# Two stages of routed experts: the section tests nested, and the tile count kept in a register

## The chip, the cores and the metric

One core of a Trainium2 chip runs the whole kernel in one launch. The time is the device time in microseconds of that execution. The engines named here are TensorE (PE; its weight loads are PEld), VectorE (DVE), ScalarE (ACT), GpSimd (POOL) and SyncE (SP). Each has a sequencer of its own that walks its own program, loads registers, takes branches and hands work to the engine; a q behind an engine's name in a row (DVEq) is such work of the sequencer.

## What is computed

A long convolution over 2 x 11456 rows of 128 numbers (done with transforms), and behind it two mixtures of experts, one after the other, over the 22912 rows that it gives. Each has 8 experts of 128 x 1024 and 1024 x 128. Cut to what matters:

```python
x = (x * y).reshape(B * S, D)                       # y: the long convolution
logits = x @ w_gate + modality_bias[modality_id]    # first mixture
e_idx = np.argmax(logits, axis=1)
for e in range(E):
    mask = e_idx == e
    if not mask.any():
        continue
    h = np.maximum(x[mask] @ w1[e], 0.0)
    out[mask] = gate_w[mask, None] * (h @ w2[e])
logits = xn @ en.T / tau                            # second mixture, xn and en of unit length
...                                                 # same loop over its own w1 and w2
```

`w_gate` is large in these inputs (its numbers are multiplied by 200), so that the first mixture sends its rows to three experts only: 22094, 7 and 811 rows. The second spreads them over all eight.

## The kernel before

The program has four parts in order: the convolution, the first routing (which rows go to which expert), the first mixture (`routed_experts`) and the second (`last_experts`). In a mixture, rows are worked through in tiles of 512 of one expert. The first has 44 + 1 + 2 = 47 tiles, the second 48, of which two of the largest expert (the lead) stand ahead of the loops.

Which experts have rows is known only on the chip. A plan of integers in SBUF holds, by slot, where each slot's tiles end: `ends[s]` to `ends[s + 1]` are the tiles of slot s, and used experts take the first slots, so that all empty slots stand behind the filled ones. Every engine loads the nine ends into registers (`limit`, line 1498) and then walks `sections` (lines 1501 to 1510): for each of the 8 slots a test (line 1504) whether the slot has tiles, and inside it a loop (line 1508) over them, with the engine's own share of a tile as its body. The eight bodies are laid down in the program one behind the other. Behind the sections each engine loads the number of tiles once more (`total`, line 1514) and goes on with what is left of the stage.

The order at the seam between the two mixtures is this. PE, behind its last body, turns the last tile's output back into rows (`send_back`, line 1677). ACT squares and copies them (lines 1761 and 1765), POOL takes the root (line 1978), and DVE makes the scale, the logits and the choice of expert (lines 1868 to 773). DVE, behind its last body, first runs `choose_lead` (lines 859 to 877), which finds the expert with most rows for the second mixture. SP waits for it (line 2099), loads two registers and issues the fetch of the first 512 rows and of the lead's weights (lines 2091, 2084 and 2086). ACT and DVE split the weights into a high and a low part (lines 2238 and 2273), and then PE begins the second mixture (its products stand in a helper, lines 1519 to 1523). DVE's order is choose_lead, the choice for the last tile, the split of the weights, the places of the last tile's rows (to line 804); POOL's is the last tile's four sends (line 1957), then two memsets and four sends that write nothing (line 2387) whose landing DVE waits for in the second mixture (line 2308).

Of the kernel before, what the change touches and what calls it, by code (L numbers as in the profile page):

```python
# [20 lines left out]
N = B * S  # L21
NE = 8
# [23 lines left out]
T = 512  # L46
# [4 lines left out]
MAXT = 64  # L51
# [795 lines left out]
ENDS = 0  # L847
# [647 lines left out]

def limit(eng, plan, s):

    return eng.value_load(plan[0:1, ENDS + s:ENDS + s + 1], min_val=0, max_val=MAXT)


def sections(eng, ends, enter, body):

    for s in range(NE):
        with eng.If(ends[s] < ends[s + 1]):
            if enter:
                enter(s, s % 2, ends[s], ends[s + 1])
            if body:
                with eng.Fori(ends[s], ends[s + 1]) as g:
                    body(g, s % 2, s, ends[s])


def total(eng, plan):

    return eng.value_load(plan[0:1, ENDS + NE:ENDS + NE + 1], min_val=N // T, max_val=MAXT)


def products(nc, pe, o, hi, lo, m_hi, m_lo, start, stop, rest):
# [8 lines left out]
def routed_experts(ctx, nc, io, k, work, block, routed, src, dst):  # L1526
# [6 lines left out]
    plan = k.plans[0]  # L1533
# [70 lines left out]
    first = First()  # L1604
# [3 lines left out]
    @block.sync  # L1608
    def _(sp):
        def load_weights(s):  # L1610
            e = sp.value_load(plan[0:1, EXPERTS + s:EXPERTS + s + 1], min_val=0, max_val=NE - 1)
            sp.dma_start(w_raw[:, 0, :], io["moe_w1"][bass.ds(e, 1)].rearrange("e d f -> d (e f)")
                         ).then_inc(w_in[0], 16)
            sp.dma_start(w_raw[:, 1, :], io["moe_w2"][bass.ds(e, 1)].rearrange("e p f -> p (e f)")
                         ).then_inc(w_in[1], 16)

        def load_at(g):

            sp.wait_ge(x_in, g * XN)
            at_g = sp.snap(sp.to_reg(g * TA), min_val=0, max_val=NHI - TA)  # L1620
            sp.dma_start(at[:], k.where[:, bass.ds(at_g, TA)]).then_inc(at_in, 16)

        sp.wait_ge(emb_zeroed, 1)
        sp.dma_start(emb[0:NE, :], io["expert_emb"]).then_inc(setup_in, 16)
        sp.dma_start(itau[:], io["tau"].to_broadcast([128, 1])).then_inc(setup_in, 16)
        sp.wait_ge(routed.planned, 1)
        load_weights(0)
        sp.wait_ge(routed.found, 2)
        sp.dma_start(at[:], k.where[:, TA:2 * TA]).then_inc(at_in, 16)

        ends = [limit(sp, plan, s) for s in range(NE + 1)]
        def enter(s, q, start, end):

            if s + 1 < NE:
                with sp.If(end < ends[s + 2]):
                    sp.wait_ge(w_ready, s * 2 + 2)
                    load_weights(s + 1)
            with sp.Fori(start, end) as g:
                load_at(g + 2)

        sections(sp, ends, enter, None)
        first.sync_total = total(sp, plan)

    @block.tensor
    def _(pe):
        pe.wait_ge(routed.planned, 1)
        ends = [limit(pe, plan, s) for s in range(NE + 1)]
        pe.sem_inc(xt_done, 1)
        pe.sem_inc(dn_done, HC)
        def turn(n):  # L1650

            pe.wait_ge(x_in, n * XN)
            for a in range(TA):
                mm = nc.tensor.transpose(px[:, a * 128:(a + 1) * 128], x[:, a, 0:D], k.identity[:])
            mm.then_inc(xt_done, 1)

        def up(g, q, c):

            pe.wait_ge(hlo_done, g * HC + (HC + c - 3))
            w = slice(c * 128, (c + 1) * 128)  # L1660
            products(nc, pe, ph[c % 4][:], w_hi[q][:, 0, w], w_lo[q][:, 0, w], x_hi[:], x_lo[:], True, True,
                     (xlo_done, g + 1) if c == 0 else None).then_inc(up_done, 1)

        def down(g, q, c):

            pe.wait_ge(hhi_done, g * HC + (c + 1))
            w = slice(c * 128, (c + 1) * 128)
            products(nc, pe, po[:], w_hi[q][:, 1, w], w_lo[q][:, 1, w], h_hi[c][:], h_lo[c][:], c == 0, c == HC - 1,
                     (hlo_done, g * HC + (HC + c + 1))).then_inc(dn_done, 1)

        def send_back(g):

            pe.wait_ge(ot_done, g + 1)
            pe.wait_ge(o_done, g + 1)
            pe.wait_ge(placed, g + 1)
            for a in range(TA):
                mm = nc.tensor.matmul(pgroups[:, a // 2, a % 2, :], oT[:, a * 128:(a + 1) * 128], to_rows[:],  # L1677
                                      start=True, stop=True)
            mm.then_inc(back_done, 1)

        def send_rank(g):

            pe.wait_ge(oh_done, g + 1)
            pe.wait_ge(o_done, g + 2)
            r.rank(nc, k, prank).then_inc(rank_done, 1)

        turn(1)
        pe.wait_ge(emb_unit, 1)
        nc.tensor.transpose(pback[:, 0, 0:128], emb[:], k.identity[:]).then_inc(emb_turned, 1)
        pe.wait_ge(emb_ready, 1)  # L1690

        def body(g, q, s, start):
            pe.wait_ge(w_ready, s * 2 + 1)
            pe.wait_ge(xhi_done, g + 1)
            for c in range(4):
                up(g, q, c)
            send_back(g)
            turn(g + 2)
            pe.wait_ge(w_ready, s * 2 + 2)
            down(g, q, 0)  # L1700
            for c in range(4, HC):
                up(g, q, c)
                down(g, q, c - 3)
            down(g, q, HC - 3)
            send_rank(g)
            down(g, q, HC - 2)
            down(g, q, HC - 1)

        sections(pe, ends, None, body)
        g = total(pe, plan)  # L1710
        send_back(g)
        first.tensor_total = g
        first.send_rank = lambda: send_rank(g)

    @block.scalar
    def _(act):
# [4 lines left out]
        act.sem_inc(ot_done, 1)  # L1721
        act.sem_inc(out_done, 1)
        act.wait_ge(routed.planned, 1)
        ends = [limit(act, plan, s) for s in range(NE + 1)]

        def split(n, q, m):

# [78 lines left out]
            nc.scalar.activation(oT[:], po[:], ACT.Copy).then_inc(ot_done, 1)  # L1806

        sections(act, ends, enter, body)
        g = total(act, plan)
        rows(g)  # L1810
        first.exponentials = lambda: exponentials(g)
        first.copy_out = lambda: copy_out(g)
# [2 lines left out]
    def _(dve):  # L1815
        ch = Chain(dve, chain)
        dve.wait_ge(zeroed, 7)
        ends = [limit(dve, plan, s) for s in range(NE + 1)]
        dve.sem_inc(o_done, 1)
        dve.sem_inc(hlo_done, HC)  # L1820
        dve.sem_inc(placed, 1)
# [108 lines left out]
            assert ch.n == KB, ch.n  # L1930

        sections(dve, ends, enter, body)
        g = total(dve, plan)
        ch = Chain(dve, chain, g * KB + K0)
        choose_lead(nc, ch, k, headed)
        factor(g, ch)
# [14 lines left out]
    def _(pool):  # L1951
# [43 lines left out]
        pool.wait_ge(emb_sq, 1)  # L1995
        nc.gpsimd.tensor_tensor(out=emb_ss[:], in0=emb_ss[:], in1=half[:, 0:1], op=ALU.pow).then_inc(emb_root, 1)
        pool.wait_ge(routed.planned, 1)
        ends = [limit(pool, plan, s) for s in range(NE + 1)]
        pool.wait_ge(at_in, 16)
        pool.wait_ge(x_free, 1)  # L2000
        gather_by(at)
# [10 lines left out]
            send(TA - 1, TA)  # L2012

        sections(pool, ends, None, body)
        g = total(pool, plan)
        pool.wait_ge(placed, g + 2)
        pool.wait_ge(out_done, g + 2)
        pool.sem_inc(issued, 1)
# [13 lines left out]
def last_experts(ctx, nc, io, k, work, block, first, src, dst):  # L2032
# [4 lines left out]
    plan = k.plans[1]  # L2037
# [43 lines left out]
    def _(sp):  # L2081
# [11 lines left out]
        def load_x(g, row):  # L2093

            sp.wait_ge(x_free, g)
            fetch_x(row)
# [17 lines left out]
        sp.sem_inc(led_sent, 1)  # L2114
        fetch_x(rows[2])
        sp.wait_ge(first.planned, 1)
        ends = [limit(sp, plan, s) for s in range(NE + 1)]
        sp.wait_ge(padded, 16 * NE)
        sp.wait_ge(first.sent, first.sync_total * (16 * TA) + 2 * 16 * TA)
        sp.sem_inc(all_sent, 1)  # L2120
# [13 lines left out]
                    load_x(g + 1, sp.snap(sp.to_reg(g * T + (next_row + T)), min_val=0, max_val=HEIGHT - T))  # L2134

        sections(sp, ends, enter, None)
        g = total(sp, plan)
        load_x(g, sp.value_load(plan[0:1, FIRSTS:FIRSTS + 1], min_val=0, max_val=HEIGHT - T))

    @block.tensor  # L2140
    def _(pe):
# [63 lines left out]
        ends = []  # L2205
# [1 line left out]
        body(1, 0, None, 0, False, True)  # L2207
        assert len(ends) == NE + 1
        sections(pe, ends, None, body)
        send_back(total(pe, plan))  # L2210

    @block.scalar
    def _(act):
# [53 lines left out]
    def _(dve):  # L2267
# [81 lines left out]
        ends = []  # L2349
# [18 lines left out]
            carry(g, Chain(dve, chain, g))  # L2368

        sections(dve, ends, None, body)  # L2370
        g = total(dve, plan)
        dve.wait_ge(back_done, g + 1)
        dve.wait_ge(sent, g * (16 * TA))
        nc.vector.tensor_copy(idx[:], meta_b[:, :, 0])
# [4 lines left out]
    @block.gpsimd  # L2379
    def _(pool):  # L2380
        last_row = pool.to_reg(N - 1)
        nc.gpsimd.memset(idx[:], BIG).then_inc(zeroed, 1)
        nc.gpsimd.memset(o[:], 0.0).then_inc(zeroed, 1)

        def send_piece(a):

            pool.indirect_dma_start(dst, bass.IndirectOffsetOnAxis(ap=idx[:, a:a + 1].bitcast(U32), axis=0),  # L2387
                                    o[:, a, :], None, bounds_check=last_row, oob_is_err=False
                                    ).then_inc(sent, 16)

        def send():

            for a in range(TA):
                send_piece(a)

        pool.wait_ge(zeroed, 2)
        send()
        pool.wait_ge(o_done, 3)
        send()
        pool.wait_ge(first.planned, 1)  # L2400

        def body(g, q, s, start):
            pool.wait_ge(o_done, g + 2)
            pool.sem_inc(issued, 1)
            send()

        ends = [limit(pool, plan, s) for s in range(NE + 1)]
        sections(pool, ends, None, body)
        g = total(pool, plan)
        first.landed()  # L2410
        for a in range(TA):
            pool.wait_ge(ended, a + 1)
            send_piece(a)
        pool.wait_ge(sent, g * (16 * TA) + 16 * TA)
        pool.sem_inc(issued, 1)
# [72 lines left out]
```

## Time and profile before

| | us |
|---|---|
| median of 3 runs | 1894.79 |
| lowest and highest | 1892.52, 1897.39 |
| the profiled execution | 1898.27 |
| its span | 1896.4 |
| PE busy in the span | 1813.2 (96%) |
| DVE busy | 1463.5 (77%) |
| ACT busy | 1172.2 (62%) |
| POOL busy | 917.4 (48%) |

The span runs from the first to the last instruction of the profiled execution, and the times in all rows count from its start. The first mixture's products run from 691 us and the second's from 1310 us. The page does not count branches and register loads as busy; an engine whose sequencer is occupied with them appears idle, and the wait is put down to "issue". One view does show them: that of a single source line.

### The profile page before, as it was taken

To read this page: it belongs to the slowest core of one execution; us is meant where nothing else is said; L and a number is where in the kernel's file an instruction comes from. 1 tells how busy PE (TensorE), PEld (TensorE's weight loads), DVE (VectorE), ACT (ScalarE), POOL (GpSimd) and SP (SyncE) were. 2 spreads that over 40 slices of the span, in tenths; PEclk is the share of its full clock that TensorE was granted. 3 is DMA by queue.
4 is the path that set the end of the run, shared out by engine and by line. 5 is a ranking of instruction groups with operands and counts; after the bars stand their busy time and mean duration, and the time that the engine had idled before them with its cause. 6 is when DMAs were issued, how large, how long until landed. Compare 5 with 4: busy or idle time off the path is not lost.

```text
span 1896.4 us, 36286 instructions
## 1 busy us (share of the span) xinstructions
PE 1813.2 (96%) x9866; PEld 1442.0 (76%) x9866; DVE 1463.5 (77%) x3283; ACT 1172.2 (62%) x2459; POOL 917.4 (48%) x888
## 2 busy tenths in 40 slices
PE   8999999999989759999999999997999999999998
PEld 5777676776758748888888888785788888888886
DVE  4757999999997767777777777775677777777776
ACT  1786555455534437777777777774566666666665
POOL 1446555554550037777776777774333333233333
PEclk9999999999989869999999999998999999999999
DMA  2003455556866621111111111225211121121221
GB/s 92 1 1 90 104 123 122 125 122 146 179 126 115 128 73 41 47 49 46 47 47 48 47 47 47 47 63 98 67 45 45 45 64 45 43 87 46 86 63 59
DMA packets 233673, 138.29 MB, mean 73 GB/s; under 512 B 142328, under 2 KB 221378, under 8 KB 233458
## 3 DMA queue, kind: packets, MB, share of 16 engines
q1 hardware_dynamic: 211634, 97.46, 22.3%
q0 software_dynamic: 21952, 39.76, 7.7%
q8 instruction: 44, 0.72, 0.2%
q14 instruction: 43, 0.35, 0.1%
HBM read 96.19 MB, written 43.09 MB: 73 GB/s over the span
## 4 chain that ended last, share of the span: by engine, by line
PE 67%; DVE 22%; issue 6%; DMA 2%; POOL 2%; ACT 1%; DVEq 0%; SPq 0%; POOLq 0%; ACTq 0%
PE ps L1519 17%; PE ps L1523 17%; PE ps L1520 17%; DVE POOLED L567 6%; DVE ps L576 3%; PE ps L405 3%; PE ps L418 3%; DVE POOLED L612 2%; DVE POOLED L583 2%; PE ps L1677 2%; DVE POOLED L602 2%; DVE POOLED L600 2%; PE ps L1164 2%; PE ps L380 1%; PE ps L2149 1%
## 5 line engine op out<-in xcount | busy, mean ns | idle before, releaser
L2387 POOL DMA_INDIRECT out<-moe_o,moe_idx x196 | 191.9, 979 | 383.2 <-DVE moe_o L2310 329.8
L2300 DVE SCALAR_TENSOR_TENSOR moe_h_lo<-ps,moe_h_hi 128x512 fp32r<-128x512 f32 x384 | 260.1, 689 | 120.4 <-ACT moe_h_hi L2234 113.3
L1519 PE MATMUL ps<-moe_x_hi,moe_w_hi 128*128 128x512 f32 x760 | 308.1, 405 | 3.2 <-ACT moe_to_rows L1791 1.2
L1519 PE MATMUL ps<-moe_h_hi,moe_w_hi 128*128 128x512 f32 x760 | 305.7, 402 | 0.5 <-ACT moe_h_hi L1753 0.5
L1523 PE MATMUL ps<-moe_h_lo,moe_w_hi 128*128 128x512 f32 x760 | 298.5, 393 | 4.2 <-DVE moe_h_lo L2300 3.0
L2234 ACT ACTIVATE moe_h_hi<-ps 128x512 fp32r<-128x512 f32 x384 | 229.6, 598 | 112.8 <-PE ps L1523 104.6
L1523 PE MATMUL ps<-moe_x_lo,moe_w_hi 128*128 128x512 f32 x760 | 299.2, 394 | 0.0
L1520 PE MATMUL ps<-moe_x_hi,moe_w_lo 128*128 128x512 f32 x760 | 298.1, 392 | 0.0
L1520 PE MATMUL ps<-moe_h_hi,moe_w_lo 128*128 128x512 f32 x760 | 296.8, 391 | 0.0
L1855 DVE SCALAR_TENSOR_TENSOR moe_h_lo<-ps,moe_h_hi 128x512 fp32r<-128x512 f32 x376 | 257.2, 690 | 34.5 <-ACT moe_h_hi L1753 28.7
L1753 ACT ACTIVATE moe_h_hi<-ps 128x512 fp32r<-128x512 f32 x376 | 225.3, 605 | 80.9 <-PE ps L1523 66.8
L1957 POOL DMA_INDIRECT rows<-moe_out,moe_r_idx x196 | 199.8, 1019 | 93.2 <-DVE moe_r_idx L804 47.3
L1964 POOL DMA_INDIRECT moe_x<-attention,moe_at x192 | 194.8, 1015 | 63.9 <-issue 58.0
L405 PEld LDWEIGHTS ps<-dft_rows_sb,scratch 107*119 107x119 f32 x1536 | 174.0, 188 | 20.8 <-issue 20.8
L405 PE MATMUL ps<-dft_rows_sb,scratch 107*119 107x108 f32 x1536 | 179.5, 271 | 7.4 <-DVE scratch L535 5.5
L1523 PEld LDWEIGHTS ps<-moe_h_lo,moe_w_hi 128*128 128x128 f32 x760 | 142.8, 188 | 39.8 <-DVE moe_h_lo L2300 4.5
L1519 PEld LDWEIGHTS ps<-moe_x_hi,moe_w_hi 128*128 128x128 f32 x760 | 144.1, 190 | 33.0 <-issue 4.6
L1523 PEld LDWEIGHTS ps<-moe_x_lo,moe_w_hi 128*128 128x128 f32 x760 | 143.8, 189 | 31.1
L1520 PEld LDWEIGHTS ps<-moe_h_hi,moe_w_lo 128*128 128x128 f32 x760 | 143.3, 189 | 27.7
L1520 PEld LDWEIGHTS ps<-moe_x_hi,moe_w_lo 128*128 128x128 f32 x760 | 144.4, 190 | 26.3
L1519 PEld LDWEIGHTS ps<-moe_h_hi,moe_w_hi 128*128 128x128 f32 x760 | 143.0, 188 | 27.3 <-ACT moe_h_hi L1753 0.7
L418 PE MATMUL ps<-scratch,dft_cols_sb 119*109 119x432 f32 x384 | 156.9, 531 | 2.1 <-DVE POOLED L567 2.1
(249 smaller groups left out, 3194.7 us busy)
## 6 DMA issues: line engine op xcount, KB each, us to landing
moe_x<-rows SPq DMA_DIRECT2D x49, 260.0 KB, 2.8
X<-in_x SPq DMA_DIRECT2D x64, 192.5 KB, 5.1
V<-in_v SPq DMA_DIRECT2D x64, 192.5 KB, 4.2
XF<-in_xf SPq DMA_DIRECT2D x64, 192.5 KB, 2.5
moe_w_raw<-in_moe_w SPq DMA_DIRECT2D x24, 512.0 KB, 4.3
SPEC<-attention SPq DMA_DIRECT2D x23, 512.0 KB, 7.5
attention<-POOLED SPq DMA_DIRECT2D x48, 220.0 KB
rows<-moe_out,moe_r_idx POOLq DMA_INDIRECT x196
```

What stands on the lines that cost most here:

```text
L405: mm = nc.tensor.matmul(p[0:KW, a, c * 2 * H1:(c + 1) * 2 * H1], W[g % 2][0:N1, a, c, 0:KW], dft_rows[0:N1, :], start=True, stop=True)
L418: mm = nc.tensor.matmul(p[0:N2, x, 0:F4], dft_cols[0:KW, x * N2:(x + 1) * N2], A[g % 2][0:KW, :, :, x, :].rearrange("p a c f -> p (a c) f" ...
L1519: nc.tensor.matmul(o, hi, m_hi, start=start, stop=False)
L1520: nc.tensor.matmul(o, lo, m_hi, start=False, stop=False)
L1523: return nc.tensor.matmul(o, hi, m_lo, start=False, stop=stop)
L1753: nc.scalar.activation(h_hi[c][:], ph[c % 4][:], ACT.Relu).then_inc(hhi_done, 1)
L1855: nc.vector.scalar_tensor_tensor(out=h_lo[c][:], in0=ph[c % 4][:], scalar=0.0, in1=h_hi[c][:].bitcast(F32), op0=ALU.max, op1=ALU.subtract) ...
L1957: pool.indirect_dma_start(dst, bass.IndirectOffsetOnAxis(ap=idx[:, a:a + 1].bitcast(U32), axis=0), out[:, a, 0:ROW], None, bounds_check=la ...
L1964: pool.indirect_dma_start(x[:, a, :], None, src, bass.IndirectOffsetOnAxis(ap=index[:, a:a + 1].bitcast(U32), axis=0), bounds_check=NB * 1 ...
L2234: nc.scalar.activation(h_hi[c][:], ph[c % 4][:], ACT.Relu).then_inc(hhi_done, 1)
L2300: nc.vector.scalar_tensor_tensor(out=h_lo[c][:], in0=ph[c % 4][:], scalar=0.0, in1=h_hi[c][:].bitcast(F32), op0=ALU.max, op1=ALU.subtract) ...
L2387: pool.indirect_dma_start(dst, bass.IndirectOffsetOnAxis(ap=idx[:, a:a + 1].bitcast(U32), axis=0), o[:, a, :], None, bounds_check=last_row ...
```

## The change

`sections` opens its tests inside one another, so that the test of slot s stands inside the block of slot s - 1, and a false one leaves all the blocks that are open. The test of slot 0 is dropped. `total` is dropped too: the last of the nine ends, which every engine holds already, is used for it.

```diff
 def limit(eng, plan, s):
 
-    return eng.value_load(plan[0:1, ENDS + s:ENDS + s + 1], min_val=0, max_val=MAXT)
+    least = N // T if s == NE else 0
+    return eng.value_load(plan[0:1, ENDS + s:ENDS + s + 1], min_val=least, max_val=MAXT)
+
+
+def limits(eng, plan):
+
+    return [limit(eng, plan, s) for s in range(NE + 1)]
 
 
 def sections(eng, ends, enter, body):
 
-    for s in range(NE):
-        with eng.If(ends[s] < ends[s + 1]):
+    with ExitStack() as nest:
+        for s in range(NE):
+            if s:
+                nest.enter_context(eng.If(ends[s] < ends[s + 1]))
             if enter:
                 enter(s, s % 2, ends[s], ends[s + 1])
             if body:
                 with eng.Fori(ends[s], ends[s + 1]) as g:
                     body(g, s % 2, s, ends[s])
-
-
-def total(eng, plan):
-
-    return eng.value_load(plan[0:1, ENDS + NE:ENDS + NE + 1], min_val=N // T, max_val=MAXT)
...
         sections(dve, ends, enter, body)
-        g = total(dve, plan)
+        g = ends[NE]
```

The last three lines stand for the same edit on every engine of both mixtures.

The instructions on DVE between slot 2's body and slot 3's, in the first mixture, before (lines 1907 and 1508 there are the test for a further slot's weights and the loop):

```order
L1850 COPY moe_meta_a<-moe_meta_c 128x8
L1508 REGISTER_ALU
L1508 COMPARE_AND_BRANCH
L1504 UNCONDITIONAL_BRANCH
L1504 COMPARE_AND_BRANCH
L1907 COMPARE_AND_BRANCH
L1833 TENSOR_TENSOR moe_w_lo<-moe_w_raw,moe_w_hi 128x1024 x2
L1907 UNCONDITIONAL_BRANCH
L1508 UNCONDITIONAL_BRANCH
L1508 ISA
```

and after (line numbers are three to eight higher):

```order
L1853 COPY moe_meta_a<-moe_meta_c 128x8
L1516 REGISTER_ALU
L1516 COMPARE_AND_BRANCH
L1512 COMPARE_AND_BRANCH
L1910 COMPARE_AND_BRANCH
L1836 TENSOR_TENSOR moe_w_lo<-moe_w_raw,moe_w_hi 128x1024 x2
L1910 UNCONDITIONAL_BRANCH
L1516 UNCONDITIONAL_BRANCH
L1516 ISA
```

The unconditional branch between the slots is gone; the test of the next slot stands directly behind the loop, once. Here its false way leads to the end of all slots.

The instructions on PE at the end of the last slot of the first mixture, and on into the second, before:

```order
L1523 MATMUL ps<-moe_h_lo,moe_w_hi 128x512
L1508 REGISTER_ALU
L1508 COMPARE_AND_BRANCH
L1504 UNCONDITIONAL_BRANCH
L1514 TENSOR_LOAD SPEC
L1514 ISA x2
L1673 REGISTER_ALU
L1677 MATMUL ps<-moe_to_rows,moe_oT 128x136 x4
L2140 UNCONDITIONAL_BRANCH
L2174 REGISTER_ALU
```

and after:

```order
L1526 MATMUL ps<-moe_h_lo,moe_w_hi 128x512
L1516 REGISTER_ALU
L1516 COMPARE_AND_BRANCH
L1509 UNCONDITIONAL_BRANCH
L1676 REGISTER_ALU
L1680 MATMUL ps<-moe_to_rows,moe_oT 128x136 x4
L2143 UNCONDITIONAL_BRANCH
L2177 REGISTER_ALU
```

The load of the count and its two register operations are gone between the last slot and line 1677 (now 1680). On DVE the same three are gone ahead of line 859.

## Rows read from the trace of the kernel before

**Rows 1.** Waits from 1290 to 1335 us: engine, line, releaser: total us, times, longest.

```profile
PE ps L1677 <- issue: 9.3, 1, 9.3
...
DVE SPEC L859 <- issue: 8.2, 1, 8.2
...
PE ps L1523 <- DVE moe_h_lo L2300: 2.5, 1, 2.5
```

**Rows 2.** Windows of the stages: length, then busy us (count) by engine, clock, DMA.

```profile
700.00:1290.00 590.00, 586.34 (x3017) 483.44 (x3016) 424.03 (x1355) 432.49 (x1221) 425.95 (x419) 1.00 0.18 47
1340.00:1888.00 548.00, 547.22 (x2583) 451.19 (x2581) 426.18 (x786) 366.00 (x646) 180.19 (x184) 1.00 0.20 59
```

**Rows 3.** Line 1504 (section tests), 1291 to 1302 us: count, ns min/median/max, starts.

```profile
L1504 PEldq COMPARE_BRANCH  x5: 219/351/4827, 1291.9 to 1301.3; - x5
L1504 ACTq COMPARE_BRANCH  x5: 45/45/45, 1293.4 to 1298.2; - x5
L1504 DVEq COMPARE_BRANCH  x5: 56/56/56, 1293.5 to 1298.4; - x5
```

**Rows 4.** Line 1504 again, tests on PE that overlap 1297 to 1301 us.

```profile
L1504 PEldq COMPARE_BRANCH  x2: 3747/4287/4827, 1292.6 to 1297.5; - x2
```

**Rows 5.** Chain that ended last, from 1291 us: start us, us, what.

```profile
1293.53 0.52 issue
...
1294.31 3.90 issue
...
1298.45 2.60 issue
1301.05 0.31 DVEq L1514
...
1301.70 0.17 DVE SPEC L859
...
1305.20 3.85 DMA moe_w_raw<-in_moe_w
1309.07 0.64 ACT moe_w_hi L2238
1309.73 0.69 DVE moe_w_lo L2273
```

**Rows 6.** DMA queues in one loop, 700 to 1250 us: packets, MB, share.

```profile
q0 software_dynamic: 13799, 25.23, 17.0%
q1 hardware_dynamic: 6441, 0.52, 0.9%
```

**Rows 7.** DMA queues around the seam, 1290 to 1312 us.

```profile
q8 instruction: 3, 0.05, 1.3%
q14 instruction: 7, 0.06, 0.9%
```

**Rows 8.** Timeline of PE at the seam: start us, us, instruction, idle before it.

```profile
1292.86 0.40 PE L1523 MATMUL ps<-moe_h_lo,moe_w_hi 128*128 128x512 f32 x1
1302.52 2.15 PE L1677 MATMUL ps<-moe_to_rows,moe_oT 128*128 128x136 f32 x8 [9.26 <-issue]
...
1310.48 0.79 PE L1519 MATMUL ps<-moe_x_hi,moe_w_hi 128*128 128x512 f32 x1 [0.43 <-DVE moe_w_lo L2273]
```

**Rows 9.** Timeline of DVE, end of the last tile's choice of expert.

```profile
1309.43 0.19 DVE L773 TENSOR_TENSOR moe_r_oh<-SPEC,moe_r_km 128x32 bf16<-128x32 f32 x1
```

**Rows 10.** Chain that ended last, 1312 to 1336 us.

```profile
1323.96 7.62 DMA out<-moe_o,moe_idx
...
1334.40 0.49 PE ps L1519
```

**Rows 11.** Window behind PE's wait for that DMA.

```profile
1335.10:1338.30 3.20, 3.20 (x11) 2.56 (x10) 0.69 (x1) 0.60 (x1) 1.95 (x2) 0.50 0.19 64
```

**Rows 12.** Waits of PE at the program's end, 1880 to 1897 us.

```profile
PE ps L2171 <- ACT moe_oT L2257: 0.8, 1, 0.8
```

**Rows 13.** Timeline of PE at the first turn of the first loop.

```profile
710.63 0.49 PE L1519 MATMUL ps<-moe_x_hi,moe_w_hi 128*128 128x512 f32 x1 [0.17 <-issue]
```

More of the change, by code:

```diff
@@ L1629, in _ @@
         sp.dma_start(at[:], k.where[:, TA:2 * TA]).then_inc(at_in, 16)
-        ends = [limit(sp, plan, s) for s in range(NE + 1)]
+        ends = limits(sp, plan)
         def enter(s, q, start, end):
@@ L1641, in _ @@
         sections(sp, ends, enter, None)
-        first.sync_total = total(sp, plan)
+        first.sync_total = ends[NE]
     @block.tensor
@@ L1646, in _ @@
         pe.wait_ge(routed.planned, 1)
-        ends = [limit(pe, plan, s) for s in range(NE + 1)]
+        ends = limits(pe, plan)
         pe.sem_inc(xt_done, 1)
@@ L1709, in _ @@
         sections(pe, ends, None, body)
-        g = total(pe, plan)
+        g = ends[NE]
         send_back(g)
@@ L1723, in _ @@
         act.wait_ge(routed.planned, 1)
-        ends = [limit(act, plan, s) for s in range(NE + 1)]
+        ends = limits(act, plan)
         def split(n, q, m):
@@ L1808, in _ @@
         sections(act, ends, enter, body)
-        g = total(act, plan)
+        g = ends[NE]
         rows(g)
@@ L1817, in _ @@
         dve.wait_ge(zeroed, 7)
-        ends = [limit(dve, plan, s) for s in range(NE + 1)]
+        ends = limits(dve, plan)
         dve.sem_inc(o_done, 1)
@@ L1932, in _ @@
         sections(dve, ends, enter, body)
-        g = total(dve, plan)
+        g = ends[NE]
         ch = Chain(dve, chain, g * KB + K0)
@@ L1997, in _ @@
         pool.wait_ge(routed.planned, 1)
-        ends = [limit(pool, plan, s) for s in range(NE + 1)]
+        ends = limits(pool, plan)
         pool.wait_ge(at_in, 16)
@@ L2014, in _ @@
         sections(pool, ends, None, body)
-        g = total(pool, plan)
+        g = ends[NE]
         pool.wait_ge(placed, g + 2)
@@ L2116, in _ @@
         sp.wait_ge(first.planned, 1)
-        ends = [limit(sp, plan, s) for s in range(NE + 1)]
+        ends = limits(sp, plan)
         sp.wait_ge(padded, 16 * NE)
@@ L2136, in _ @@
         sections(sp, ends, enter, None)
-        g = total(sp, plan)
+        g = ends[NE]
         load_x(g, sp.value_load(plan[0:1, FIRSTS:FIRSTS + 1], min_val=0, max_val=HEIGHT - T))
@@ L2209, in _ @@
         sections(pe, ends, None, body)
-        send_back(total(pe, plan))
+        send_back(ends[NE])
     @block.scalar
@@ L2370, in _ @@
         sections(dve, ends, None, body)
-        g = total(dve, plan)
+        g = ends[NE]
         dve.wait_ge(back_done, g + 1)
@@ L2405, in body @@
             send()
-        ends = [limit(pool, plan, s) for s in range(NE + 1)]
+        ends = limits(pool, plan)
         sections(pool, ends, None, body)
-        g = total(pool, plan)
+        g = ends[NE]
         first.landed()
```

## The prediction

> **What bounds the kernel now.** I read the tenths of the span first, then the waits, then the chain that ended last, and then the branches themselves. The two expert stages are bound by TensorE: from 700 to 1290 us it is busy for 586.34 of 590.00 us, and from 1340 to 1888 us for 547.22 of 548.00 [rows 2]. Nothing done in a loop can be won there by taking registers or branches away. What is left is the seam between the stages. There PE waits 9.3 us before line 1677 and DVE 8.2 us before line 859, both put down to "issue", that is, to nothing but the engine's own sequencer [rows 1]. The timeline agrees: PE's last product starts at 1292.86 and the next matmul at 1302.52, after 9.26 idle [rows 8].
>
> The branches of line 1504 say what the sequencers do in that hole. Between 1291 and 1302 us PE, ACT and DVE each run five of them [rows 3]. There are eight slots, so three were filled and slots 3 to 7 are empty: the first stage skips five sections, one after the other. On PE two of the five took 4.83 and 3.75 us [rows 4], though a cheap one takes 0.22 [rows 3]. On DVE the instruction itself is 0.06 long and the cost stands behind it, as "issue" of 0.52, 3.90 and 2.60 us [rows 5]. In the same stretch the instruction queues moved 3 and 7 packets [rows 7], and in the 550 us of one loop they moved none, for they have no row there [rows 6]. So a skip costs next to nothing while its target is already held, and a fetch when it isn't. That is this trace's reading, and it is the mechanism on which the forecast rests.
>
> The Trainium skill ("Runtime: NRT & Kernel Launch", section on instruction fetch mechanics) says that instructions are prefetched in sequence only and that a taken branch out of the held window waits for a DMA fetch. By that rule one long jump waits for one fetch and then finds the rest coming in by itself; it would give the forecast below. The trace agrees as far as near skips being cheap and two in five dear; no run yet shows a jump over five sections at once.
>
> **Which wait ends last at the seam.** The chain that ended last goes through DVE, not PE [rows 5]: the skips until 1301.05, the load of the count, line 859 at 1301.70 (choose_lead, which finds the first expert of the second stage), then SyncE's loads and the weights' DMA from 1305.20 to 1309.05, ACT's half split at 1309.07, DVE's at 1309.73, done at 1310.42. PE's first product of the second stage starts at 1310.48 [rows 8], 8.78 after line 859.
> PE has a path of its own that is nearly as long: from its matmul at 1302.52 over ACT, POOL and DVE's routing of the last tile to line 773, which ends at 1309.62 [rows 9], 0.11 ahead of the DVE split. It would let PE start 7.96 after 1302.52.
>
> **The change, part by part.**
> Nesting, on DVE: today from the first skip's end to line 859 it is 1301.70 - 1293.53 = 8.17. With one jump to the end of all sections, four tests, the near skips and one of the two dear ones are gone, and the load of the count too (1301.70 - 1301.05 = 0.65). What stays is one fetch. The trace has two prices for it: 3.90 for the first and 2.60 for the one directly behind it [rows 5], which may have been under way already. The jump is now the first to leave what is held, so I take 3.90, and 0.05 for the way to line 859: 3.95. Gain on DVE 8.17 - 3.95 = 4.22. Bounds: with the 2.60 it is 5.5; with no fetch at all, at the 0.52 of the near skip, 7.6; if both fetches are still paid, only the near skips (0.52 and four tests of 0.06 with their small gaps, together about 1.0) and the load go, 1.6; and if only the load goes, 0.65.
> Nesting, on PE: the dear ones began at 1292.6 and 1297.5 [rows 4]; the jump now begins in the first one's place, at 1291.9 [rows 3], and pays the dearer 4.83: 1296.7. Today 1.0 lies between the end of the last test (1301.3 + 0.22, rows 3) and the matmul at 1302.52. Of it the count is 0.65, as on DVE, and 0.35 stays, so the matmul of line 1677 starts at about 1297.1, 5.4 earlier. By PE's own path the second stage could start at 1297.1 + 7.96 = 1305.1, by DVE's at 1297.48 + 8.78 = 1306.26. DVE's ends last, so PE's extra 1.2 is hidden, and the seam gains 4.2.
> ACT, POOL and SP: ACT's skips end at 1298.2 [rows 3] and then it waits for PE's matmuls of 1302.52; with one jump and a fetch of the 3.90 that DVE pays it is ready at 1297.4 or so, and PE's matmuls, 2.15 long, end at 1299.2. POOL stands in the last tile's body waiting for PE by way of ACT, and SP has run ahead and waits for line 873. So these skips cost nothing now and save nothing; the cover that ACT has left is 1.8.
> The first section's test is dropped on every engine, once in each stage: 0.06 on DVE and at most 0.22 on PE, the cheapest of rows 3. PE's sequencer is ahead of its matmuls there, and I cost it at nothing; without that cover it would be 0.2 a stage, as a gain.
> The count in a register: in the first stage its 0.65 is in the sum above. In the second it is loaded while PE waits 0.8 for ACT's last copy [rows 12], so nothing. The range given to the load changes no instruction's kind. The second stage has all eight slots filled (PE has no wait at any edge between them, rows 2), so nesting skips nothing there.
>
> **What takes the gain back.** Behind the seam the chain leads through the last sends of the first stage on POOL to the DMA of 7.62 us from 1323.96, and PE waits 2.5 for it [rows 1, 10]. All of this is started by DVE's routing of the last tile, which stands behind line 859 and the split in DVE's order, so it moves with DVE by the same 4.2. After it PE is busy to the end, and the 4.2 reach the end of the program.
> The clock: after that wait PE ran from 1335.10 to 1338.30 at a granted 0.50, eleven matmuls [rows 11]. That is 3.2 us at 1.2 GHz where 1.6 would do. Whether such a stretch follows the wait hangs on where the wait falls; the low stretch of the seam itself is hidden in that 2.5 wait. If it is spared, 1.6 more are gained.
>
> The profiled execution took 1898.27 for a span of 1896.40; it becomes 1894.07. The median of the runs shown is 1894.79, 3.5 below it, and I subtract the same 4.2 from it: 1890.6.
>
> **The rivals.**
> Spared clock: 4.2 + 1.6 = 5.8, 1889.0. For it: the wait will start elsewhere. Against: nothing makes it shorter.
> Two fetches remain: the far target may lie at the end of what is fetched, or PE and DVE stop once more just behind it. Gain 0.65 to 1.6, about 1893.7. For it: two fetches in a row in rows 5; against: the second was needed only because code was skipped again.
> Cheaper fetch: 2.60, or none. 5.5 to 7.6, so 1887 to 1889. Against: the jump goes farther than any of today's, and PE and DVE each paid twice on that way.
> Slower: the loop's edge. At its first turn the loop cost PE 0.17 of issue [rows 13]; in all others nothing, because the sequencer is ahead. If the moved code made each turn pay it, over some 93 looped tiles, that is 15.8 more, less 4.2: 1906.4. It decides from some 25 tiles on (4.2 / 0.17). Against it: the loop's body is the same on every engine, and no instruction was fetched in 550 us of looping [rows 6].
> That it doesn't do what it says: if a false test led only to the end of the next block in, and from there outwards one by one, the skips would stay as many. The blocks all end at one place, with nothing between their ends, so I give it little and count it with the second rival.
>
> **How the numbers follow.** Forecast 0.49, spared clock 0.14, two fetches or no effect 0.20, cheaper fetch 0.13, slower 0.04. What a measurement of this kernel can tell from no change is 0.3%, 5.7 us. The forecast and the second rival lie within it. Spared clock and the cheaper fetch lie at or beyond it, together 0.27, a little of which runs' scatter takes and gives back. So faster 0.27, same 0.69, slower 0.04. The range: the 0.65 at the weak side gives 1894.1, and 7.6 at the strong side 1887.2; with the scatter of the runs (1892.5 to 1897.4) a little outside, 1886.5 to 1894.6.
>
> **What would show it.** In the seam each of PE, ACT and DVE has one section test, not five, and no load of the count. DVE's wait before choose_lead falls from 8.2 to about 4.0, PE's before its rows' matmul from 9.3 to about 3.8, and the first product of the second stage follows choose_lead by 8.8 as before. The 2.5 wait behind it stays. I am wrong if DVE's wait is 6 us or more (two fetches), if PE's branch ends last after all, if PE's wait behind the seam grows by what was won, or if the stretches inside the loops change.

## The result, and the profile after

The changed kernel takes 1891.12 us (1889.55 to 1892.39, 10 runs) where the kernel before, run beside it, takes 1894.53 (1892.07 to 1897.79, 10 runs). The ratio is 0.9978 with an interval from 0.9969 to 0.9987: 3.4 us less by the medians and 4.2 by the ratio, about 0.2%. The forecast was 1890.6, a gain of 4.2.

The changed kernel's profile has a span of 1889.1. The waits around the seam answer to [rows 1]; the columns are the same. Its lines are eight higher inside `sections` (1512 was 1504) and three higher behind it (1680 was 1677, 2152 was 2149, 1522 was 1519, 2276 was 2273).

```profile
DVE SPEC L859 <- issue: 4.7, 1, 4.7
...
PE ps L2152 <- DMA moe_x<-rows: 4.6, 1, 4.6
PE ps L1680 <- issue: 4.3, 1, 4.3
...
PE ps L1522 <- DVE moe_w_lo L2276: 1.9, 2, 1.5
```

DVE's wait before choose_lead fell from 8.2 to 4.7 and PE's before the last tile's rows from 9.3 to 4.3. New is 1.5 of waiting for DVE's split of the weights (0.4 before), and 4.6 for the first rows of the second mixture (3.0 before): PE is ahead and DVE's path ends last. The section tests of the seam, as in [rows 3]:

```profile
L1512 PEldq COMPARE_BRANCH  x1: 5211/5211/5211, 1292.8 to 1292.8; - x1
L1512 ACTq COMPARE_BRANCH  x1: 45/45/45, 1294.2 to 1294.2; - x1
L1512 DVEq COMPARE_BRANCH  x1: 56/56/56, 1294.4 to 1294.4; - x1
```

One test on each engine in place of five. On PE it takes 5.21, more than either dear one of [rows 4]. The chain that ended last, as in [rows 5]:

```profile
1294.45 4.65 issue
1299.10 0.17 DVE SPEC L859
...
1302.67 3.66 DMA moe_w_raw<-in_moe_w
1306.35 0.64 ACT moe_w_hi L2241
1307.01 0.69 DVE moe_w_lo L2276
```

One "issue" of 4.65 stands where there were 0.52, 3.90 and 2.60, the load of the count is gone, and line 859 starts at 1299.10. The 4.65 is as long as all of the first part of the old hole: in [rows 5] the near skips and the first dear one together run from 1293.53 to 1298.21, that is 4.68. What is gone is the rest, from 1298.21 to line 859 at 1301.70: two tests, the second dear skip and the load, 3.49. Behind it the chain is the old one: weights' DMA, ACT's half, DVE's. PE's timeline, as in [rows 8]:

```profile
1293.61 0.40 PE L1526 MATMUL ps<-moe_h_lo,moe_w_hi 128*128 128x512 f32 x1
1298.30 2.15 PE L1680 MATMUL ps<-moe_to_rows,moe_oT 128*128 128x136 f32 x8 [4.29 <-issue]
1305.09 1.09 PE L2152 MATMUL ps<-SPEC,moe_x 128*128 128x128 f32 x4 [4.63 <-DMA moe_x<-rows]
...
1307.76 0.79 PE L1522 MATMUL ps<-moe_x_hi,moe_w_hi 128*128 128x512 f32 x1 [1.46 <-DVE moe_w_lo L2276]
```

From the start of PE's last product of the first mixture to its first of the second, which I call the seam, it was 1310.48 - 1292.86 = 17.62 and is 1307.76 - 1293.61 = 14.15: 3.47 less, which is the difference of the medians. The page of each profile counts the packets of the instruction queues (q8 and q14) over the whole program. The kernel before moved 44 on q8 and 43 on q14; the changed kernel moved one less on each:

```profile
q8 instruction: 43, 0.70, 0.2%
q14 instruction: 42, 0.34, 0.0%
```

The loops did not change. Here are two windows, as in [rows 2] (the second is 8 us shorter here):

```profile
700.00:1290.00 590.00, 587.64 (x3011) 484.51 (x3012) 422.73 (x1349) 431.11 (x1219) 424.50 (x418) 0.99 0.17 47
1340.00:1880.00 540.00, 539.83 (x2553) 446.02 (x2552) 421.18 (x774) 362.19 (x639) 179.86 (x184) 1.00 0.20 58
```

and PE's waits from 1320 us to the end:

```profile
PE ps L1522 <- DVE moe_h_lo L2303: 0.8, 1, 0.8
...
PE ps L1526 <- DVE moe_h_lo L2303: 0.5, 1, 0.5
PE ps L1522 <- issue: 0.2, 1, 0.2
```

The kernel before had the first of these waits too, beside the 2.5 of [rows 1]:

```profile
PE ps L1519 <- DVE moe_h_lo L2300: 0.8, 1, 0.8
```

So the wait of 2.5 is now 0.5, and the one of 0.8 stayed. From 1329.70 to 1332.90, behind it, the granted clock was 1.00. This pair of profiles differs by 1896.4 - 1889.1 = 7.3, twice the medians' difference: 3.47 at the seam, 0.75 lost ahead of it, and 585.9 less 581.3, that is 4.6, between the second mixture's first product and the end. The experiment "before_again" shows whose 4.6 these are.

### The profile page after: what moved, and what is told of

The parts are those of the page before. It is cut to its first block, busy times and chain, and to the rows that moved or that the text cites. A ratio compares the mean times of both kernels' runs of the same rounds, so it can differ in the third digit from the quotient of the medians.

```text
span 1889.1 us, 36229 instructions
## 1 busy us (share of the span) xinstructions
PE 1812.4 (96%) x9866; PEld 1442.1 (76%) x9866; DVE 1466.1 (78%) x3283; ACT 1172.0 (62%) x2459; POOL 917.0 (49%) x888
## 4 chain that ended last, share of the span: by engine, by line
PE 67%; DVE 22%; issue 6%; POOL 2%; DMA 2%; SPq 1%; ACT 1%; DVEq 0%; POOLq 0%; ACTq 0%
PE ps L1522 17%; PE ps L1526 17%; PE ps L1523 17%; DVE POOLED L567 6%; DVE ps L576 3%; PE ps L405 3%; PE ps L418 3%; DVE POOLED L612 2%; DVE POOLED L583 2%; PE ps L1680 2%; DVE POOLED L602 2%; DVE POOLED L600 2%; PE ps L380 1%; PE ps L1164 1%; PE ps L2174 1%
```

## The experiments

All kernels were compared with the kernel before on the same chip. Times are in us. The seam is read from the PE timeline of each one's single profile, as above; "PE rows" is the start of the last tile's rows' matmul counted from the same last product. The last two columns are that profile's packets on the two instruction queues over the whole program, and the ratio of the times.

| kernel | DVE's wait | PE rows | seam | first product to end | packets q8, q14 | ratio, interval |
|---|---|---|---|---|---|---|
| before | 8.2 | 9.7 | 17.6 | 585.9 | 44, 43 | |
| before_again | 8.3 | 9.6 | 17.8 | 581.3 | 44, 43 | |
| changed | 4.7 | 4.7 | 14.2 | 581.3 | 43, 42 | 0.9978, 0.9969 to 0.9987 |
| nest_only | 5.2 | 5.0 | 15.1 | 581.4 | 43, 42 | 0.9987, 0.9978 to 0.9997 |
| count_only | 7.5 | 8.9 | 16.8 | 581.4 | 44, 43 | 1.0001, 0.9992 to 1.0010 |
| flat_pe | 4.6 | 8.4 | 16.3 | 581.1 | 44, 42 | 0.9994, 0.9985 to 1.0003 |
| flat_dve | 8.1 | 5.3 | 18.0 | 581.4 | 43, 43 | 1.0006, 0.9997 to 1.0015 |
| four_slots | 0.6 | 1.1 | 11.4 | 581.1 | 41, 40 | 0.9966, 0.9954 to 0.9978 |
| five_slots | 0.6 | 1.1 | 12.5 | 582.6 | 42, 41 | 0.9968, 0.9954 to 0.9982 |
| six_slots | 4.5 | 4.3 | 14.2 | 582.0 | 42, 42 | 0.9987, 0.9974 to 0.9999 |
| tail_inside | 0.2 | 1.1 | 12.7 | 581.5 | 43, 43 | 0.9977, 0.9968 to 0.9986 |
| tail_all | 0.2 | 1.1 | 15.2 | 582.9 | 43, 44 | 0.9985, 0.9976 to 0.9994 |

In every kernel the gain by the ratio and the gain at the seam agree within 1.2. The packets tell whose fetch it is. With only PE left flat (flat_pe), q8 is back at 44 and q14 stays at 42; with only DVE left flat (flat_dve), q14 is back at 43 and q8 stays at 43; the register alone (count_only) changes neither.

**nest_only.** The nesting without the register:

```diff
-        g = ends[NE]
+        g = total(pe, plan)      # and so on every engine
```

> Tests nested as in the changed kernel, but every engine loads the tile count again behind its sections. The seam is counted from the start of PE's last product of the first mixture to its first product of the second: 17.6 us before, 14.15 in the changed kernel. Theory (DVE pays for fetched code, one fetch instead of two, and the count's load is its own 0.65): DVE's wait before choose_lead 4.71 + 0.65 = 5.35, the seam 14.8, the time 2.8 below before (ratio 0.9985). Rival (the gain is in the tests and loads that are gone, not in the fetch): each engine keeps a load, so the gain halves, seam about 16.

Its waits:

```profile
DVE SPEC L859 <- issue: 5.2, 1, 5.2
...
PE ps L1679 <- issue: 4.6, 1, 4.6
```

DVE's wait is 0.5 longer than in the changed kernel, about what the load's price says; at the seam 2.5 of the 3.5 is in the nesting. The seam is 0.3 longer than foreseen, for the weights took 4.29 to land in place of 3.66.

**count_only.** The register without the nesting:

```diff
-    with ExitStack() as nest:
-        for s in range(NE):
-            if s:
-                nest.enter_context(eng.If(ends[s] < ends[s + 1]))
+    for s in range(NE):
+        with eng.If(ends[s] < ends[s + 1]):
```

> Tests one behind the other as before; the tile count is taken from the register. Theory: DVE's wait 8.23 - 0.65 = 7.6, seam 17.0, the time 0.65 below before (ratio 0.9997), which can't be told from none. Rival: a test or load costs more than its row says, and this alone gives 1.5 or more.

Its waits:

```profile
PE ps L1678 <- issue: 8.5, 1, 8.5
...
DVE SPEC L859 <- issue: 7.5, 1, 7.5
```

0.7 less on DVE, 0.8 on PE, and a time that can't be told from none. At the seam the two parts add up: 0.9 and 2.5 against 3.5 together. The times are too scattered to show it (0.9987 and 1.0001 against 0.9978, each known to 0.0009).

**flat_pe and flat_dve.** The changed kernel with one engine's sections of the first mixture left one behind the other, as in the kernel before (`flat_sections`):

```diff
-        sections(pe, ends, None, body)      # flat_dve: sections(dve, ends, enter, body)
+        flat_sections(pe, ends, None, body)
```

> The changed kernel with PE's sections of the first mixture not nested (count in the register everywhere). Theory (the seam ends with the later of DVE's path and PE's own, which runs over ACT, POOL and DVE's choice of expert and is 7.96 long): PE's rows' matmul starts 9.0 behind the last product's start instead of 4.7, and with 7.96 behind it the seam is 17.0: nearly all the gain is gone, ratio 0.9997. Rival (only DVE's path decides, as the chain of before says): seam 14.2, ratio 0.998.

> The changed kernel with DVE's sections of the first mixture not nested (count in the register everywhere). Theory: DVE's wait 7.6 while PE's is 4.3, and with 8.7 from choose_lead to the first product the seam is 17.0, ratio 0.9997. Rival (PE's own path decides): its matmul starts 4.7 behind the last product and 7.96 later PE could go on, seam 12.7 to 14.2, ratio 0.998.

The waits of flat_pe, then its chain that ended last:

```profile
PE ps L1691 <- issue: 8.0, 1, 8.0
...
DVE SPEC L859 <- issue: 4.6, 1, 4.6
```

```profile
1298.30 7.35 issue
...
1305.69 1.04 POOL moe_norm L1992
...
1308.64 0.17 DVE moe_r_km L770
...
1309.07 0.69 DVE moe_w_lo L2287
```

The chain now runs through POOL's 7.35 of waiting for ACT's squares, the root, the choice of expert and the split at 1309.07, with PE's rows at the head of it, and not through choose_lead. In flat_dve it is the other one, with both fetches in it:

```profile
1295.74 4.16 issue
...
1300.13 2.91 issue
1303.05 0.16 DVE SPEC L859
...
1306.64 4.02 DMA moe_w_raw<-in_moe_w
1310.69 0.64 ACT moe_w_hi L2252
```

Both kernels hold the count in the register, so the one to compare with is count_only, at 16.8. Nesting on every engine but PE brings 0.5 at the seam (16.3), nesting on every engine but DVE brings nothing (18.0, which is 1.2 longer), and nesting on all brings 2.6 (14.2): two paths of nearly one length, and the seam ends with the later. An experiment on one engine would have missed the gain. Both missed the 17.0 foreseen. Flat_pe is 0.7 shorter, for PE's two dear tests took 4.29 and 3.61 and not 4.83 and 3.75. Flat_dve is 1.0 longer: DVE's wait is 8.1 and not 7.6, and the weights took 4.02 to land. The price of a fetch is not a constant, and no run shows what sets it.

**four_slots, five_slots, six_slots.** The number of sections laid down in the first mixture:

```diff
-        for s in range(NE):
+        for s in range(slots):      # 4, 5 or 6 in the first mixture, 8 in the second
```

> The changed kernel with room for four slots only in the first mixture, on every engine (so it leaves out rows of a fifth expert, which these inputs don't have): one empty section is skipped instead of five, and the code behind it is near. Theory (the cost is the fetch of code that isn't held, so it hangs on the distance of the jump): no dear test on PE, ACT or DVE, DVE's wait before choose_lead about 0.7, PE's rows' matmul 1.2 behind the start of the last product, the seam 0.6 + 0.7 + 8.7 = 10.0, the time 7.6 below before (ratio 0.9960). Rival (a jump out of the loops costs a fetch wherever it leads): DVE's wait 4.7, seam 14.2, ratio 0.9982.

> As the kernel with four slots, with five: the jump leads over two empty sections (rows of a sixth expert, which these inputs don't have, would be left out). In the kernel before, the skips over slots 3 and 4 were cheap on PE and DVE and the one over slot 5 was dear, so code two sections on is still held. Theory: no dear test, DVE's wait 0.6, seam 11.4, ratio 0.9966 as with four. Rival (the price grows with the distance in steps of a section, or any jump beyond the next section is dear): DVE's wait 2 or more, seam 12.5 to 14.2.

> As the kernel with four slots, with six: the jump leads over three empty sections (rows of a seventh expert would be left out). Theory: one dear test on PE, ACT and DVE, as long as in the changed kernel with five empty sections: DVE's wait 4.0 to 4.7, seam 14.2, ratio 0.998. Rival (the price grows with the distance): DVE's wait clearly below 4, seam between 12 and 13.5.

The waits of four_slots:

```profile
PE ps L2152 <- DMA moe_x<-rows: 5.3, 1, 5.3
...
PE ps L1522 <- DVE moe_w_lo L2276: 2.6, 1, 2.6
...
PE ps L1680 <- ACT moe_oT L1809: 0.7, 1, 0.7
...
DVE SPEC L859 <- issue: 0.6, 1, 0.6
```

No engine waits for a fetch here: DVE waits 0.6 and PE only for ACT's copy. It is the fastest kernel here, 0.9966, though five_slots with 0.9968 can't be told from it. But the seam is 11.4 and not 10.0, and its chain that ended last says where:

```profile
1297.56 5.08 DMA moe_w_raw<-in_moe_w
```

The weights need 5.08 to land in place of 3.66, and that is the 1.4. SP is not held up: it issues the rows' fetch 1.92 behind the start of line 873, and 1.83 behind it in the changed kernel. In those 5.08 the software queue, on which POOL's last sends go, moved 0.11 MB; while the weights landed in the changed kernel it moved none. In six_slots it moved 0.03 MB and they took 3.90, in five_slots 0.12 MB and 6.05, in tail_all 0.16 MB and 6.42. So the landing grows where it comes beside these sends; that they are the cause is not shown, and in nest_only it took 4.29 with none.

With five sections, PE:

```profile
1297.01 0.38 PE L1680 MATMUL ps<-moe_to_rows,moe_oT 128*128 128x136 f32 x1 [0.69 <-ACT moe_oT L1809]
1299.38 1.41 PE L1680 MATMUL ps<-moe_to_rows,moe_oT 128*128 128x136 f32 x7 [1.99 <-issue]
```

The test is cheap as foreseen, but PE's rows stop for 1.99 after the first matmul: PE is past the jump and stops again, for issue. That the jump's target was held and the code right behind it wasn't is the reading that fits; no run tests it alone. Neither theory had this. The seam is 12.5 where 11.4 was foreseen, but the chain that ended last does not go through PE's stop. It goes through the weights, 1.0 slower again:

```profile
1300.95 6.05 DMA moe_w_raw<-in_moe_w
```

With six sections, the test on PE and DVE's wait:

```profile
L1512 PEldq COMPARE_BRANCH  x1: 4896/4896/4896, 1292.1 to 1292.1; - x1
```

```profile
DVE SPEC L859 <- issue: 4.5, 1, 4.5
```

Three empty sections cost what five cost (4.90 and 4.5 against 5.21 and 4.7). So the price is a step and not a slope: DVE's wait is 0.6 for one section or two and 4.5 or 4.7 for three or five; PE's test is cheap at two (with a stop of 1.99 behind it) and dear at three. Each of these kernels runs one test and no load, so tests and loads are not the cause. The step lies where the kernel before had it, at its third skip. Whether it hangs on the distance or on where the code happens to lie in the fetched pieces is open: no run moved the code without changing the number of sections.

**tail_inside and tail_all.** An attempt at a faster kernel that still serves any number of filled slots: what the other engines wait for is done ahead of the long jump.

```diff
+            if leave and s + 1 < NE:
+                past = eng.snap(eng.to_reg(ends[s + 1] + 1), min_val=1, max_val=MAXT + 1)
+                with eng.If(ends[NE] < past):
+                    leave(ends[NE])
+            elif leave:
+                leave(ends[NE])
...
-        sections(pe, ends, None, body)
+        sections(pe, ends, None, body, send_back)
```

DVE's `leave` is choose_lead (its last step's wait, `ch.settle()`, moves behind the jump); in tail_all ACT has one too, its rows of the last tile.

> The changed kernel with choose_lead on DVE and the last tile's turn back into rows on PE laid down once more behind each loop, under a test that the slot is the last filled one, so that both run ahead of the long jump and the fetch falls into waits for other engines. Theory: choose_lead starts 0.9 behind the start of PE's last product, PE's rows' matmul 1.2; the fetch of ACT, whose rows stand behind its jump, is then last: ready at 5.9, with ACT's rows 1.6, POOL's root 1.0, DVE's choice 2.3 and the split 0.8 the seam is about 11.8, 5.8 below before (ratio 0.9969) and 2.3 below the changed kernel. Rival (DVE's and PE's own fetches come at a worse place, since two must still be paid before the second mixture, and the extra tests add to it): seam 14 or more, no better than the changed kernel.

> The kernel with the tail inside, with ACT's squares and copies of the last tile laid down inside the sections too. Theory: ACT's rows start right behind PE's matmul, 1.1 + 1.1 behind the start of PE's last product at the earliest, and end 2.6 later; POOL's root and DVE's choice no longer wait for ACT's fetch, but the split of the weights does, since it stands behind ACT's jump: ready at about 10.3, the split done at 12.0. Seam 12.0 against 12.7 in the kernel with the tail inside, ratio 0.9975, which can't be told from its 0.9977. Rival (ACT's fetch was wholly paid in the rows' path): seam 10 to 11, ratio 0.9965.

In tail_inside DVE starts choose_lead after 0.2 and PE its rows 1.1 behind the last product, and the seam is 1.4 shorter than in the changed kernel, where 2.3 was foreseen; the time (0.9977 against 0.9978) can't be told from it. ACT shows where it went:

```profile
1299.78 0.37 ACT L1768 ACTIVATE moe_sq<-ps,moe_meta_b 128x128 f32<-128x128 f32 x1 [4.57 <-issue]
...
1302.49 0.20 ACT L1768 ACTIVATION_READ_ACCUMULATOR moe_sq<-ps,moe_meta_b 128x1 f32 x1 [1.29 <-issue]
```

ACT's fetch (4.57) is last, as foreseen. What was not foreseen is that it stops a second time, for 1.29, in the middle of its squares. In tail_all I expected 12.0 and got 15.2:

```profile
1300.97 6.42 DMA moe_w_raw<-in_moe_w
1307.39 2.48 issue
```

```profile
1306.33 0.23 ACT L1779 ACTIVATE moe_r_ez<-moe_r_z 128x32 f32<-128x32 f32 x1 [5.25 <-DVE moe_r_z L759]
1309.87 0.63 ACT L2251 ACTIVATE moe_w_hi<-moe_w_raw 128x512 fp32r<-128x512 f32 x1 [3.31 <-issue]
```

The weights landed after 6.42, and ACT came 2.48 later. It is not the jump's own fetch that this waits for: at 1306.33 ACT runs line 1779, which stands behind the jump. It is a second stop of 3.31 behind that line, as in tail_inside but now on the path of the weights. DVE, too, waited 5.8 for issue behind its jump. So moving a jump moves the stop behind it as well, and it is hidden only where the same engine would have waited longer for something else.

**before_again.** The kernel before once more, unchanged.

> The kernel before once more, for a second profile. Theory: the long landing of POOL's empty sends (7.7 us) and the low clock behind it in the first profile are of that execution; here the landing is 5.2 to 5.7 as in the kernels since, from the second mixture's first product to the end it takes 581.4 and not 585.9, while the seam is 17.6 again. Rival: they belong to the kernel before, and the changed kernel gains there too: 585.9 again.

Its waits at the seam, the landing of POOL's empty sends, and a window behind PE's wait for them (as in [rows 11]):

```profile
PE ps L1677 <- issue: 9.2, 1, 9.2
...
DVE SPEC L859 <- issue: 8.3, 1, 8.3
```

```profile
1327.32 5.79 DMA out<-moe_o,moe_idx
```

```profile
1337.00:1341.00 4.00, 4.00 (x21) 3.33 (x20) 1.38 (x2) 1.72 (x3) 1.77 (x2) 1.00 0.16 51
```

The seam is the old one, the landing 5.79 and not 7.62, and of PE's waits behind it only the one of 0.8 is there. The granted clock is 1.00, and it takes 581.3 to the end as in the changed kernel. So the 4.6 that the pair of profiles showed behind the seam belong to one execution and not to the change. Yet this execution took 1896.96, more than the 1894.42 of the kernel before beside it. The rest came ahead of the seam: PE's last product starts at 1296.05 here and at 1292.86 in the first profile. Over the twelve profiles it starts between 1292.0 (count_only) and 1296.2 (nest_only), in no order of the changes. A single execution's time therefore says little about 3 us at the seam.

## Why the prediction was right

The step that carried it held: what the profile calls "issue" at the seam is the skipping of empty sections, its price is in fetches of code and not in tests, one of the two dear ones goes, and nothing behind takes the gain back. The series with four, five and six sections and the packets of the two instruction queues show the first three, and the column "first product to end" the last.

By its steps. The load of the count: 0.65 on DVE; count_only gives 0.75 less waiting there. The fetch that stays was taken as 3.90 (3.95 with the way to line 859) and measured 4.65, so DVE gained 3.5 and not 4.2. This is the term that was mis-sized, and the rows of before already held its size. The forecast took the first dear skip at 3.90 and counted the near skips in front of it (0.52 and two tests) as saved beside it. But near skips and dear one together, from the first test's start, took 4.73 there, 4.87 in before_again, 4.78 in count_only and 4.99 in flat_dve, and the single jumps that replaced them took 4.53 to 4.71 to line 859 or to the load. The near skips cost nothing of their own, as if the fetch had been under way since the first test. The gain is what stood behind the first fetch. PE shows the same: from its first test's start to the end of its first dear one it took 5.5 before and 5.2 in the changed kernel. PE's gain ahead of its rows: 5.4 foreseen, 9.66 - 4.69 = 5.0 measured. That DVE's path ends last: right, by 1.5 of PE's waiting where I had 1.2; flat_pe shows that 1.2 was little cover.

The median came within 0.5 of the forecast's 1890.6, in part by luck: the gain was 0.8 short of 4.2, and the kernel before, measured again, was 0.3 faster than the 1894.79 it started from. The ratio's interval, 0.9969 to 0.9987, can't tell 3.5 from 4.2 either; the seam does.

One reading of the prediction was wrong without harm. It let ACT's skips end at 1298.2 [rows 3], but that is where the last test starts, and on DVE a dear skip's cost stands behind its test. In tail_inside ACT is ready 5.6 behind the start of PE's last product; in the changed kernel PE's rows call for it 6.9 behind. That cover is 1.3, not 1.8. And the 2.5 wait, which was to stay, did not: it belonged to one execution.

The rivals. Two fetches: wrong for this jump, but it is what happened to PE in five_slots and to ACT in tail_inside, which stopped again just behind their jumps. It could have happened here, and the profile of before had no row on it. Spared clock: the changed kernel's profile shows it, and so does before_again, so it is of the execution; as a gain of the change it is wrong. Cheaper fetch: wrong, it was dearer. Slower by the loops' edges: wrong; PE waits 0.2 once for issue in the second mixture's loops and no more.

The rule of the Trainium skill ("Runtime: NRT & Kernel Launch", instruction fetch mechanics), that a taken branch out of the held window waits for a DMA, agrees with the series of four, five and six sections, in which DVE waits 0.6 on one side of the step and 4.5 on the other, and with the packet that each engine's queue saves.

## What to carry to other kernels

A wait put down to "issue" next to runtime branches is a question of where the code lies: count the taken jumps and find which leave the code that is held. Here a near one cost 0.2 to 0.6, and a far one 4.5 to 5.8, counted from the first jump of the row and with the near ones ahead of it inside that price. Make it one far jump in place of several, on all engines whose paths end within a microsecond or two of each other, since on one alone it brought 0.5 or nothing; or keep the skipped code short. Before a gain behind the place of the change is believed, profile the kernel before a second time.

## What the runs showed of the hardware

One far jump takes as long as the near and the first far one of a row of skips together: 4.5 to 4.7 on DVE against 4.7 to 5.0. The idle behind the first far skip alone reads 3.90 to 4.16 there. The second far one of a row is cheaper, 2.51 to 2.91 on DVE and 3.53 to 3.75 on PE. PE's single far jump took 4.90 to 5.79, and 6.53 and 6.75 in tail_all and tail_inside. I have no cause for these spreads that a run shows.

An engine can stop again behind a jump that it has passed: PE for 1.99 one matmul after a cheap jump (five_slots), ACT for 1.29 (tail_inside) and 3.31 (tail_all) after dear ones.

PE's wait costs once more in its clock. The eight matmuls of the last tile's rows took 2.15 at a granted clock of 0.50 after 9.26 of idling (before) and also after 4.29 (changed), and 1.19 at 1.00 after 0.69 (four_slots).
